# Attention and the token phase of a three-stage kernel in one block: earlier token transposes, tokens stored by tile, a reordered tail

### What is the reference?

```python
attn = softmax(scale * mean_of_pairs(q) @ k.T) @ v          # per head
x = attn.transpose(0, 2, 1, 3).reshape(2304, 512)
logits = x @ phi                                            # 2304 x 32
d = exp(logits - logits.max(0)); d /= d.sum(0) + 1e-9       # over the tokens
slot_input = (d.T @ x).reshape(8, 4, 512)
for e in range(8):
    slot_out[e] = np.maximum(slot_input[e] @ w1[e], 0) @ w2[e]
c = softmax(logits, axis=1)
x = c @ slot_out.reshape(32, 512)
xn = x / sqrt(mean(x * x, -1) + 1e-6) * rms_g
g = xn @ w_gate
out = (g * sigmoid(g) * (xn @ w_val)) @ w_out
```

### What was edited?

Both parts are emitted in one block on the same eight PSUM banks. TensorE does two token jobs inside the drain, before the last head outputs are transposed, and waits for the last normalisations only at the jobs that need them. x_nat is stored tile by tile, so that the second group's second quarter of first-layer weights (w1_second) lies over tiles 0 and 1 alone and is loaded after these two tiles of z. The first group's slot outputs are transposed inside the second group's first layer. The copies of the stacked combination weights are divided between ScalarE and VectorE. In the tail the first broadcast of the inverses comes before the last two value shares, value matmuls come before stacked shares that are needed later, and the other four broadcasts move among the output matmuls of chunk 0, tiles 3 to 6.

```diff
@@ -649,6 +654,8 @@
 
         def pair(at):
             for t in range(NTILE):
+                if (at.pair, t) == (NPAIR, 6):
+                    drain()
                 for j in range(3):
                     job(at, JOBS.index(("main", t, j)))
                     if at.pair < NPAIR:
...
@@ -862,10 +867,10 @@
             bank = bank_of(at, k)
             dve.wait_ge(job_ready, job_count(at, k))
             if at.step is None:
-                where = bass.ds((at.pair - 1) * NI * P, NI * P)
+                where = bass.ds((at.pair - 1) * P, P)
             else:
-                where = bass.ds(at.step * (2 * NI * P) + (at.pair - 1) * NI * P, NI * P)
-            x_pair = x_nat[:, where].rearrange("p (i h d) -> p i h d", i=NI, h=2)
+                where = bass.ds(at.step * (2 * P) + (at.pair - 1) * P, P)
+            x_pair = x_nat[:, :, where].rearrange("p i (h d) -> p i h d", h=2)
...
+
+
+
+
...
@@ -976,14 +988,15 @@
     row_group = mem.sb("row_group", [P, B], FP32)
 
     mem.at = mem.x_end - 4 * NPAIR * NI * P
+    w1_second = mem.sb("w1_second", [P, 4, F1], FP32)
+    assert mem.at == mem.x_end - 4 * (NI - 2) * NPAIR * P
+    mem.at -= SLOT
+    comb_cat = mem.sb("comb_cat", [P, NI * B, 4, NS], F32R)
+    plain_t = mem.sb("plain_t", [P, NTOK + P - TAIL], F32R)
     hid = mem.sb("hid", [P, F1], FP32)
     hid_t = mem.sb("hid_t", [P, FC, P], FP32)
     st_plain = mem.sb("st_plain", [P, KT, NS], FP32)
     st_scaled = mem.sb("st_scaled", [P, KT, NS], FP32)
-    w1_second = mem.sb("w1_second", [P, 4, F1], FP32)
-    mem.at -= SLOT
-    comb_cat = mem.sb("comb_cat", [P, NI * B, 4, NS], F32R)
-    plain_t = mem.sb("plain_t", [P, NTOK + P - TAIL], F32R)
     spread = mem.sb("spread", [P, 2, 4, 4, NS], F32R)
     gram = mem.sb("gram", [P, NS], FP32)
     comb_t = mem.sb("comb_t", [P, SQ], FP32)
...
@@ -1033,23 +1046,34 @@
     def slots_sync(sp):
         sp.wait_ge(lt_step, NI)
         sp.dma_start(w1_next[2][:, 0:3, :], mem.w1_v[4:7, :, 2, :].rearrange("e p f -> p e f")).then_inc(w1_in[2], 16)
-        sp.wait_ge(z_ready, 1)
+        sp.wait_ge(z_step, 1)
         sp.dma_start(w1_next[1], mem.w1_v[4:8, :, 1, :].rearrange("e p f -> p e f")).then_inc(w1_in[1], 16)
         sp.wait_ge(slots_done, 1)
         sp.dma_start(w1_next[2][:, 3, :], mem.w1_v[7, :, 2, :]).then_inc(w1_in[2], 16)
 
+    FIRST_JOBS = 2
+
+    def token_transposes(pe, n):
+        i = xt_jobs[n][0][1]
+        rows = rows_of(i)
+        if n >= NTB:
+            pe.wait_ge(xt_out_v if n % 2 else xt_out_a, (n - NTB) // 2 + 1)
+        elif n == B - 1:
+            pe.wait_ge(att.out_by_dve, att.normalised("O0"))
+        elif n == NTB - 1:
+            pe.wait_ge(att.out_by_dve, att.normalised("O1"))
+        for m, (b, _) in enumerate(xt_jobs[n]):
+            for c in range(KT):
+                at = rows * (KT * m + c)
+                last = nc.tensor.transpose(banks[:, n % NTB, at:at + rows], x_tiles[0:rows, b, i, c, :],
+                                           ident[0:rows, 0:rows])
+        last.then_inc(xt_ready, 1)
+
+    def drain_tensor(pe):
+        for n in range(FIRST_JOBS):
+            token_transposes(pe, n)
+
     def slots_tensor(pe):
-        def token_transposes(i):
-            for n in jobs_of(i):
-                if n >= NTB:
-                    pe.wait_ge(xt_out_v if n % 2 else xt_out_a, (n - NTB) // 2 + 1)
-                rows = rows_of(i)
-                for m, (b, _) in enumerate(xt_jobs[n]):
-                    for c in range(KT):
-                        at = rows * (KT * m + c)
-                        last = nc.tensor.transpose(banks[:, n % NTB, at:at + rows], x_tiles[0:rows, b, i, c, :],
-                                                   ident[0:rows, 0:rows])
-                last.then_inc(xt_ready, 1)
 
         def logits(i):
             if i == 0:
@@ -1065,14 +1089,16 @@
                                             start=(c == 0), stop=(c == KT - 1), tile_position=(0, 32 * b))
             last.then_inc(lt_step, 1)
 
-        token_transposes(0)
+        for n in range(FIRST_JOBS, B):
+            token_transposes(pe, n)
         for i in range(1, NI):
-            token_transposes(i)
+            for n in jobs_of(i):
+                token_transposes(pe, n)
             logits(i - 1)
         logits(NF)
 
         def keep_busy():
-            nc.tensor.matmul(banks[:, NTB - 1, :], ident[:], x_nat[:, 0:NF * P], start=True, stop=True)
+            nc.tensor.matmul(banks[:, NTB - 1, :], ident[:], x_nat[:, 0, 0:NF * P], start=True, stop=True)
 
         keep_busy()
         pe.wait_ge(peak_spread, 1)
...
@@ -1096,6 +1122,8 @@
                 last = nc.tensor.matmul(z_ps[32 * b:32 * b + 32, :], exp_l[0:rows, i, b, :],
                                         x_tiles[0:rows, b, i, :, :], start=(i == 0), stop=(i == NI - 1),
                                         tile_position=(0, 32 * b))
...
+        instruction.then_inc(step, 1)
+        dve.wait_ge(step, steps[0])
+
+    def constants(dve):
         nc.vector.memset(high_mask[:], 1.0)
         nc.vector.memset(tok_b[:], 0.0)
-        then(nc.vector.tensor_reduce(fold[:], ident[:, :].rearrange("p (b s) -> p s b", b=4), axis=AX.X, op=ALU.add))
-        then(nc.vector.memset(high_mask[32:64, :], 0.0))
-        then(nc.vector.memset(high_mask[96:128, :], 0.0))
+        nc.vector.tensor_reduce(row_group[:], ident[:, :].rearrange("p (b s) -> p b s", b=B), axis=AX.X, op=ALU.add)
+        then_on(dve, nc.vector.tensor_reduce(fold[:], ident[:, :].rearrange("p (b s) -> p s b", b=4), axis=AX.X, op=ALU.add))
+        then_on(dve, nc.vector.memset(high_mask[32:64, :], 0.0))
+        then_on(dve, nc.vector.memset(high_mask[96:128, :], 0.0))
+        then_on(dve, nc.vector.tensor_copy(same_slot[:, :].rearrange("p (b s) -> p b s", b=B),
+                                           fold[:, :].unsqueeze(1).broadcast_to([P, B, NS])))
+
...
@@ -1315,13 +1347,13 @@
     rows_ps = banks[0:NI * B, 3, 0:P]
     w_ps = banks[:, 4:6, :]
     tb3 = banks[:, 6:8, :]
-    INV_BANK = (1, 3, 4, 5, 3)
+    inv_ps = banks[:, 1, :]
 
     gram_ready, gram_step, yt_ready = sem("gram_ready"), sem("gram_step"), sem("yt_ready")
...
         return NFT * n + f
 
-    def shares_out_before(place):
-        return (place + 1) // 2, place // 2
+    PIECES_BY_DVE = (0, 4, 3)
+    SPREAD_AT = 3
+
+    def pieces_out(place):
+        by_dve = sum(k in PIECES_BY_DVE for k in STACK_ORDER[:place + 1])
+        return by_dve, place + 1 - by_dve
 
     o_rows = out.rearrange("(b s) d -> b s d", b=B)
 
...
@@ -1417,12 +1455,21 @@
                                  start=True, stop=True)
 
         def group_transposes():
-            pe.wait_ge(ct_out, len(ct_jobs))
+            pe.wait_ge(ct_out_a, 3)
+            pe.wait_ge(ct_out_v, 2)
             for i in range(NI):
                 rows = P if i < NF else TAIL
                 last = nc.tensor.transpose(tb2[:, i // NF, P * (i % NF):P * (i % NF) + rows],
                                            comb[0:rows, i].rearrange("p b s -> p (b s)"), ident[0:rows, 0:rows])
             last.then_inc(cb_ready, 1)
+
+        def slot_transposes(g):
+            pe.wait_ge(o_out, g + 1)
+            if g:
+                pe.wait_ge(st_out, g)
+            for c in range(KT):
+                last = nc.tensor.transpose(st_ps[:, P * c:P * c + P], so_sb[:, P * c:P * c + P], ident[:])
+            last.then_inc(st_ready, 1)
 
         for g in range(NG):
 
...
@@ -1435,6 +1482,8 @@
                     pe.wait_ge(mem.weight_in[r], 16)
             for c in range(KT):
                 if g:
+                    if c == 1:
+                        slot_transposes(0)
                     pe.wait_ge(w1_in[c], 32 if c == 2 else 16)
                 for n in range(2):
                     for r in range(4):
...
@@ -1482,14 +1531,8 @@
                                             w, start=(f == 0), stop=(f == FC - 1),
                                             tile_position=(0, 32 * r))
             last.then_inc(o_ready, 1)
-            if g:
-                keep_clock(2)
-            pe.wait_ge(o_out, g + 1)
-            if g:
-                pe.wait_ge(st_out, g)
-            for c in range(KT):
-                last = nc.tensor.transpose(st_ps[:, P * c:P * c + P], so_sb[:, P * c:P * c + P], ident[:])
-            last.then_inc(st_ready, 1)
+        keep_clock(2)
+        slot_transposes(NG - 1)
 
         def share(m, c):
...
@@ -1505,9 +1548,10 @@
             if j == 0:
                 pe.wait_ge(share_lo, m + 1)
             if stack_place(k) >= 2:
-                by_dve, by_act = shares_out_before(stack_place(k) - 1)
+                by_dve, by_act = pieces_out(stack_place(k) - 2)
                 pe.wait_ge(wl_out_v, by_dve)
-                pe.wait_ge(wl_out_a, by_act)
+                if by_act:
+                    pe.wait_ge(wl_out_a, by_act)
             nc.tensor.matmul(tb3[:, k % 2, 0:QW], spread[:, 0, j].rearrange("p a s -> p (a s)"),
```

(147 more changed lines are left out.)

52 lines of the change are left out of this document (26 added, 26 removed).

### Where does the old version spend its time?

How to read it: one execution, slowest core, us unless ns; L and a number is a source line. 1 busy time by engine, 2 the same in 40 slices (tenths; PEclk the granted TensorE clock), 3 DMA queues, 4 the chain that set the end, 5 groups by cost and what they waited for, 6 DMA issues and landing times. The chain is left out here.

```text
span 805.6 us, 16312 instructions
## 1 busy us (share of the span) xinstructions
PE 786.8 (98%) x5286; PEld 585.6 (73%) x5286; DVE 500.0 (62%) x967; ACT 460.9 (57%) x873; POOL 181.3 (23%) x243
## 2 busy tenths in 40 slices
PE   7999999999999999999999999989998999999997
PEld 7777777777777777777777777766344888888876
DVE  6766667666666676666756666644325566666665
ACT  5676676676766667666767676642123454434333
POOL 6351331522414325133152240000002330000000
PEclk9999999999999999999999999999998899999999
DMA  8539747365383463744836518586997001010010
GB/s 229 124 88 289 202 104 180 81 150 119 90 201 82 123 157 78 175 103 102 188 74 148 122 34 239 219 290 227 401 400 303 0 1 53 1 52 21 33 52 27
DMA packets 83032, 112.02 MB, mean 139 GB/s; under 512 B 45361, under 2 KB 47409, under 8 KB 82481
## 3 DMA queue, kind: packets, MB, share of 16 engines
q1 hardware_dynamic: 82832, 111.24, 48.7%
q10 hardware_dynamic: 160, 0.26, 0.1%
HBM read 71.37 MB, written 4.72 MB: 94 GB/s over the span
## 5 line engine op out<-in xcount | busy, mean ns | idle before, releaser
L579 PE MATMUL scores<-k_stack,q_stack 128*128 128x384 f32 x960 | 275.1, 376 | 2.8 <-DVE q_stack L796 2.4
L766 ACT COPY pt<-tbank 128x384 f32<-128x384 f32 x288 | 138.2, 480 | 152.8 <-PE tbank L516 152.7
L516 PE MATMUL tbank<-ident,probs 128*128 128x128 f32 x1296 | 219.5, 278 | 0.4 <-ACT probs L738 0.3
L516 PEld LDWEIGHTS tbank<-ident,probs 128*128 128x128 f32 x1296 | 156.5, 140 | 67.8 <-issue 41.9
L738 ACT ACTIVATE probs<-scores,neg_max 128x1152 f32<-128x1152 f32 x144 | 175.9, 1222 | 7.4 <-DVE neg_max L836 3.0
L612 PE MATMUL obank<-pt,v_in 128*64 128x320 f32 (+1 forms) x1152 | 167.3, 417 | 0.9 <-ACT o_t L753 0.9
L832 DVE TENSOR_REDUCE row_max<-scores 128x1 f32<-128x384 f32 x144 | 80.1, 556 | 117.0 <-PE scores L579 115.5
L579 PEld LDWEIGHTS scores<-k_stack,q_stack 128*128 128x128 f32 x960 | 147.8, 191 | 3.8 <-ACT k_stack L378 2.6
L825 DVE TENSOR_REDUCE row_max<-scores 128x1 f32<-128x768 f32 x144 | 136.6, 948 | 2.2 <-PE scores L579 1.6
L612 PEld LDWEIGHTS obank<-pt,v_in 128*64 128x64 f32 x1152 | 72.0, 136 | 58.1 <-issue 25.8
L887 DVE COPY pt<-tbank 128x384 f32<-128x384 f32 x144 | 80.2, 557 | 36.8 <-PE tbank L516 34.1
(11 more groups left out here) (217 smaller groups left out, 702.7 us busy)
## 6 DMA issues: line engine op xcount, KB each, us to landing
weights<-in_moe_w SPq DMA_DIRECT2D x7, 2048.0 KB, 11.4
v_in<-in_v SPq DMA_DIRECT2D x16, 576.0 KB, 4.0
k_in<-in_k SPq DMA_DIRECT2D x30, 288.0 KB, 4.9
k_stack<-k_hi SPq DMA_DIRECT2D x30, 288.0 KB, 3.6
k_stack<-k_lo SPq DMA_DIRECT2D x30, 288.0 KB, 3.6
q_in<-in_q SPq DMA_DIRECT2D x14, 512.0 KB, 5.1
slots_of_four<-in_moe_w SPq DMA_DIRECT2D x12, 512.0 KB, 11.2
q_stack<-q_hi SPq DMA_DIRECT2D x30, 144.0 KB, 3.3
```

The source lines that it names most:

```text
L516: last = nc.tensor.transpose(tbank[:, bank, cols], src, ident[0:rows, 0:rows])
L579: last = nc.tensor.matmul(scores[:, bank, 0:CH], q_stack[at.par][:, h, order, cols], k_stack[at.par][:, h, keys], start=(x == 0), stop=(x ...
L766: nc.scalar.copy(pt_out(at, e), pt_from(at, e)).then_inc(out_by_act, 1)
```

### How long did it take before?

| | us |
|---|---|
| median of three runs | 806.6 |
| lowest, highest | 804.18, 806.7 |
| the profiled execution | 807.56 |
| its span | 805.6 |
| TensorE busy in the span | 786.8 (98%) |
| TensorE's mean granted clock | 0.991 of full |

### Did it help?

Run time stayed within half a per cent, down by 0.37%.

| | before | after |
|---|---|---|
| median of 12 executions, us | 804.34 | 801.85 |
| lowest, highest | 802.86, 807.28 | 799.89, 803.29 |
| profiled execution, us | 807.56 | 800.13 |
| its span, us | 805.6 | 798.3 |
| its mean granted clock | 0.991 | 0.998 |

The ratio is 0.9963 (95% interval 0.9949 to 0.9977): faster by 3.0 us, where 8.0 us were forecast (the two medians lie 2.5 us apart). The two traces differ by 7.3 us, more than twice that.

What follows compares the result with a forecast made beforehand. The prediction took the weight stream to bind behind the hand-over. Its savings of 1.7, 2.8 and 3.5 us summed to 8.0 us, for a forecast of 798.5 us, between 794.5 and 802.0 us.

Steps and rivals of the forecast that it cites:

- The step on the hand-over: Between attention and token phase: three token jobs in TensorE's two idles, and no block boundary, were to save 1.7 us.
- The step on the weight stream: Second group's first-layer weights: one load waiting for two tiles only was to land the value weights earlier, saving 2.8 us.
- The step on the tail: Value-weight landing to output matmuls: moved broadcasts and value matmuls, 5.1 us taken off, 1.6 us given back, 3.5 us saved.
- a margin on either side of the sum: First output matmuls: 2 to 4 us more saved if clock keeps up, 1 to 3 us lost if slowness spreads.

### Why the prediction had the direction and missed the size

The main cause of the measured gain is the hand-over from attention to the token phase. The token transposes in attention's drain, and one block instead of two, bring the logits 1.65 us earlier (15.90 to 14.25 us from the last attention sums to the load that the logits release, called the logits' load below). All of it reaches the landing of the value weights: with the early load alone put back to its old place the time from the logits' load to the last value share (the slot outputs times the last quarter of the value weights) was 60.42 us, the same as in the kernel before. Putting the transposes back behind the normalisation cost 2.1 us of the whole (804.09 against 802.0 us), and 1.6 us among executions with a mean clock of 0.998 or more. The second part is the clock, which the new tail keeps: with the new tail alone on the kernel before 1.3 us were gained (804.5 us, ratio 0.9984, 0.9967 to 1.0001), with the old tail alone put back on the changed kernel 1.7 us were lost (803.74 against 802.0 us). The earlier load gave about 0.6 us by the traces, which can't be told from nothing. Together 3.5 to 4 us, where the change measured 3.0 us (ratio 0.9963, 0.9949 to 0.9977) and 3.5 us (0.9956, 0.9935 to 0.9977). The earlier slot transposes and the divided copies of the combination weights were not tried alone.

That 801.85 us lies inside the forecast's 794.5 to 802.0 us, by 0.15 us, is luck. The forecast was taken from a median of 806.6 us over three executions; the kernel before timed beside the changed one had 804.34 us, and from there the same saving of 8.0 us would have given 796.3 us.

**The step on the hand-over (1.7 us) was right.** It put three jobs of four token transposes into TensorE's two idles and took away the block boundary. The traces show 1.40 us for the three jobs and 0.25 us for the boundary. It left out that the idle there also loses the clock in some executions. In three of four traces with the old hand-over the granted clock was 0.68 to 0.74 from 540 to 545 us and the stretch took 17.56 instead of 15.90 us; in six traces of the one-block kernels the clock stayed at 1.00. One of these six had the transposes put back, and TensorE busy for 3.32 of the 5 us before, against 3.05 us with the old hand-over. So the gain is 1.65 us in some executions and 3.3 us in others.

**The step on the weight stream (2.8 us) was wrong by most of its size.** It held that one load of the second group's first-layer weights, issued 2.8 us earlier behind two tiles of token sums, brings the value weights as much earlier, since the stream is full behind it. The load did go out 2.7 us earlier behind the logits' load, but the stream behind it is not full: the next two loads are released by the slots and by TensorE's first layer, which came only 1.8 us earlier, by the hand-over and nothing else (the first of them 10.30 us behind the logits' load in both kernels). The early transfer was nearly over when the next was issued, and the rate fell to 319 to 352 GB/s over 9 us, against 399 to 422 GB/s in most of the same time with the late load. From the logits' load to the last value share four traces with the late load took 60.3 to 60.4 us, and five with the early load 58.5, 59.2, 59.6, 60.8 and 61.0 us. With the load alone put back the kernel took 802.1 us, no more than the changed one, though that was timed in other sessions (801.85 and 802.0 us). The gap in the stream had moved behind the load instead of closing. Why it costs 1 us in one execution and 3 us in another isn't settled. In the two slowest of the five the last value weights took 21.3 us to land instead of 19.7 to 19.8 us.

**The step on the tail (3.5 us) was wrong in what it gave back, and in part of what it took off.** It moved one broadcast of the inverses ahead of the last shares and the four others among the output matmuls. The part taken off ahead of the output matmuls was forecast at 5.1 us and measured 5.8 us (12.1 to 6.3 us from the landing to the first output matmuls). Some of that is clock: four traces with the old order took 12.1, 11.6, 11.5 and 10.5 us there, the one with the least half clock the shortest. What it gives back was forecast at 1.6 us, for the four broadcasts. From the first output matmuls to the second group (twelve output matmuls each) of chunk 1, the second chunk, the time went from 46.99 to 49.16 us, although the old stretch held a first group at half clock (4.88 instead of 2.74 us): 4.3 us given back at equal clock. The four broadcasts make 2.85 us of it. One between two groups puts them 4.05 instead of 3.17 us apart: its two matmuls take 0.42 and 0.23 us, and the twelve behind it 2.95 instead of 2.72 us. The displaced copies of the tail's inverses on VectorE hold up another group. From the landing to the second group of chunk 1 the old order would take about 54.7 us at full clock (an estimate from four traces, below) and the new one takes 55.4 us, so by that some 3.6 us are taken off and 4.3 us given back: about equal. With the new tail alone the executions at a mean clock of 0.998 or more had a median of 803.54 us, those of the kernel before 804.18 us, and that mean still leaves room for 3 us at half clock in the old tail.

**The base was not what the sum was taken from.** The trace of before held 10 us of half clock behind the landing. The prediction named the stretch and left its price to a margin on either side of the sum, and it subtracted 8.0 us from 806.6 us. In one session the kernel before had executions near 803.4 us with the clock all but kept (11 of 30, mean clock 0.998 or more) and near 806.4 us without (19 of 30), and the traced one, at 807.56 us, was of the second kind. The traced execution of after was a quick one, 800.13 us against a median of 801.85 us, with the shortest of the five times from the logits' load to the last value share. That is how two traces differ by 7.3 us and two medians by 2.5 us. The 3.61 us between the two traces from the last value share to the second group of chunk 1 are, by an estimate, the clock: this stretch took 59.0, 57.5, 57.4 and 56.2 us in four traces with the old order, falling with the half-clock time in it (10.2, 6.8, 6.9 and 3.4 us). A line through the four meets zero half clock near 54.7 us, and the new order takes 55.4 us.

**What keeps the clock in the new tail is open.** That TensorE's idles around the landing lose it was tested by filling three of them with matmuls on unused banks in the kernel before: busy for 9.34 of the 10 us ahead of the stretch it still fell to 0.66 over the next 10 us, and the kernel took 805.99 us (ratio 0.9994, 0.9976 to 1.0012). The Trainium skill ("TensorE: Matmul & The Clock Gate", Part 1: The HAM clock gate) says that a gate passes full or half clock by how busy the array was recently, and that its window runs free of the kernel, so that one kernel differs from run to run. The spread of the same kernel from 0.991 to 1.000 agrees with the second; a busier stretch that lost the clock where a less busy one (8.09 us, the new tail alone) kept it isn't explained by busy time as this profile counts it. A rival that no run tries stands nearer to the fall: in the old order three broadcasts of the inverses, each two matmuls with 20 rows, run within 3 us, and in all five traces with that order the clock falls 1.5 to 4.0 us behind the start of the first. The new order sets them 4.05 us apart.

### What carries over to other kernels?

Before a span is subtracted from, lay the timed executions beside their granted clocks: a trace with a half-clock stretch is one member of a mixture, and a term won from that stretch counts only for the share of executions that have it. Before an earlier load is credited with its whole lead, read what releases each of the next two, and whether they fall inside its transfer: here they were released no earlier, and 2.7 us of lead gave 0.6 us on average. Small matmuls moved into a dense loop can cost more than their own time: price them by the distance of the groups around them (here 0.88 us instead of about 0.4 us each).

### What did the runs show of the hardware?

Two TensorE matmuls of 512 columns with 20 rows, set between groups of matmuls with 128 rows, took 0.42 us (the first) and 0.23 us (the second), and the group of twelve behind them took 2.95 instead of 2.72 us, with the granted clock at 1.00.

Half clock (1.2 of 2.4 GHz) behind the landing of the value weights appeared in all five traces with the old tail and in none of the five with the new one, and it lasted from 3.4 to 10.2 us. Three of the five with the old tail had TensorE busy for 0.81, 0.75 and 0.93 of the 10 us from 610 to 620 us, right ahead of it. What it depends on is not shown.
